# Head 1's hash marks made by ScalarE and the lower bit sums kept in the marks' tile

## What was changed

The lower sums (`minus_lo`) go into rows 64 to 119 of `marks` instead of `bits`. ScalarE makes head 1's marks for the transfers and its query marks (VectorE did), and head 0's second query mark. For head 0, GpSimd copies the first half of q's lower part and VectorE makes the first key mark, the other way round from before. The bit sums of head 0 take each half's upper and lower part together, and the waits of `bit_sums` are moved ahead of the transposes before it.

```diff
@@ -120,7 +120,7 @@
         s_lo = sem("qk_lo_ready")
         s_first = sem("pool_first_parts")
         s_first_a = sem("act_first_parts")
-        s_mk1 = sem("dve_second_query_marks")
+        s_mk1 = sem("act_second_query_marks")
         s_dh = [sem("qk_hi_placed_0"), sem("qk_hi_placed_1")]
         s_dh0 = [sem("first_q_hi_placed_0"), sem("first_q_hi_placed_1")]
         s_dl = [sem("qk_lo_placed_0"), sem("qk_lo_placed_1")]
@@ -171,7 +171,7 @@
             p_low = sb(att, "p_low", [P, DH + P], F32R)
             p_up = sb(att, "p_up", [P, DH + 2 * P], F32R)
             p_up_halves = p_up[:, DH:].rearrange("p (a n) -> p a n", a=2)
-            minus_lo = bits[DH:DH + BITROWS]
+            minus_lo = marks[DH:DH + BITROWS].bitcast(F32)
             q_hh = sb(att, "q_hh", [P, 2, SEQ], F32R)
             q_lm = sb(att, "q_lm", [P, 2, SEQ], F32R)
             k_hl = sb(att, "k_hl", [P, 2, SEQ], F32R)
@@ -593,7 +593,6 @@
                     pool.wait_ge(ldq[s], LOAD * (head + s))
                     if isinstance(i, int) and i == 2:
                         pool.wait_ge(s_first_a, 6)
-                        pool.wait_ge(s_mk0, 1)
                         for half in range(2):
                             pool.wait_ge(s_dh0[half], LOAD)
                     if i >= 2:
@@ -669,12 +668,10 @@
                 pool.wait_ge(s_hi0, 1)
                 pool.wait_ge(s_hi, 1)
                 nc.gpsimd.tensor_copy(k_hm[0:DH, 0], qk_hi[DH:P, 0]).then_inc(s_first, 1)
-                pool.wait_ge(s_first, 1)
-                pool.wait_ge(s_bit, 1)
-                pool.wait_ge(c_first, 16)
-                from_, f, addend = mark_rows(32, 0)
-                nc.gpsimd.tensor_scalar(marks_at(k_hm, 0, 0), from_, f, addend, ALU.mult, ALU.add).then_inc(s_first, 1)
+                pool.wait_ge(s_lo0, 1)
+                nc.gpsimd.tensor_copy(q_lm[0:DH, 0, 0:HALF], qk_lo[0:DH, 0, 0:HALF]).then_inc(s_first, 1)
                 pool.wait_ge(s_first, 2)
+                pool.wait_ge(s_first_a, 3)
                 split_qk(1, 1, 0)
                 split_v(0, 0, 0)
 
@@ -727,8 +724,7 @@
                     upto(s_bit, act, i)
                     if isinstance(i, int) and i == 2:
 
-                        act.wait_ge(s_mk1, 2)
-                        act.wait_ge(s_mk, 1)
+                        act.wait_ge(s_md, MARKED - UNMARKED)
                     nc.scalar.activation(minus_lo, bit_bank()[DH:DH + BITROWS], ACT.Copy,
                                          scale=-1.0).then_inc(s_neg, 1)
 
@@ -745,6 +741,20 @@
                         upto(s_add, act, i - 1)
                     nc.scalar.activation(pv_sb[:, h, 2 * P * k:2 * P * (k + 1)], po[:, :],
                                          ACT.Copy).then_inc(s_pe, 1)
+
+                def query_marks(i, half, done):
+
+                    act.wait_ge(s_bit, i + 1)
+                    from_, f, addend = mark_rows(0, half)
+                    nc.scalar.activation(marks_at(q_lm, i, half), from_, ACT.Identity, bias=addend,
+                                         scale=f).then_inc(done, 1)
+
+                def second_marks():
+
+                    act.wait_ge(s_bit, 2)
+                    rows = slice(0, FIRST_ROWS)
+                    nc.scalar.activation(marks[rows], bits[rows], ACT.Identity, bias=factor[3][rows],
+                                         scale=factor[2][rows]).then_inc(s_mk, 1)
 
                 act.wait_ge(c_sign, 4)
                 halves_of = [slice(0, HALF), slice(HALF, SEQ)]
@@ -768,6 +778,8 @@
                                      scale=f).then_inc(s_first_a, 1)
                 nc.scalar.activation(q_hh[0:DH, 0, HALF:SEQ], qk_hi[0:DH, 0, HALF:SEQ], ACT.Copy).then_inc(s_first_a, 1)
                 nc.scalar.activation(q_lm[0:DH, 0, HALF:SEQ], qk_lo[0:DH, 0, HALF:SEQ], ACT.Copy).then_inc(s_first_a, 1)
+                act.wait_ge(c_rows, 1)
+                query_marks(0, 1, s_first_a)
                 exp(0, 0)
                 exp(0, 1)
 
@@ -785,6 +797,11 @@
                             if p == 1:
                                 lower_sums(i + 2)
                             exp(t, jj + 3)
+                            if first and p == 0:
+                                second_marks()
+                                query_marks(1, 0, s_mk1)
+                            if first and p == 1:
+                                query_marks(1, 1, s_mk1)
                             pv_out(pair_of(t, jj) - 1, i if p else i - 1, h if p else 1 - h, (p - 1) % GROUPS)
                 attention_loop(act, body)
 
@@ -818,7 +835,7 @@
 
                     upto(s_mk, dve, i - 1)
                     if isinstance(i, int) and i == 2:
-                        dve.wait_ge(s_mk1, 2)
+                        dve.wait_ge(s_mk1, 1)
                     nc.vector.tensor_tensor(bits[0:BITROWS], bit_bank()[0:BITROWS], minus_lo,
                                             ALU.is_gt).then_inc(s_bit, 1)
 
@@ -826,29 +843,18 @@
 
                     dve.wait_ge(s_bits, i + 1)
                     if i == 1:
-                        dve.wait_ge(s_mk0, 3)
-                        dve.wait_ge(s_first, 2)
-                        dve.wait_ge(s_first_a, 4)
+                        dve.wait_ge(s_mk0, 2)
+                        dve.wait_ge(s_first_a, 7)
                     nc.vector.tensor_scalar(bits[0:FIRST_ROWS], first_bits[0:FIRST_ROWS], 0.0, None,
                                             ALU.is_gt).then_inc(s_bit, 1)
 
-                def query_marks(i, half):
-
-                    dve.wait_ge(s_bit, i + 1)
-                    from_, f, addend = mark_rows(0, half)
-                    nc.vector.tensor_scalar(marks_at(q_lm, i, half), from_, f, addend, ALU.mult,
-                                            ALU.add).then_inc(s_mk1 if i else s_mk0, 1)
-
                 def mark(i):
                     if not exists(i, NHEAD):
                         return
                     dve.wait_ge(s_bit, i + 1)
-                    second = isinstance(i, int) and i == 1
-                    if not second:
-                        upto(s_md, dve, MARKED * (i - 1) - UNMARKED)
-                    rows = slice(0, FIRST_ROWS if second else BITROWS)
-                    nc.vector.tensor_scalar(marks[rows], bits[rows], factor[2][rows], factor[3][rows], ALU.mult,
-                                            ALU.add).then_inc(s_mk, 1)
+                    upto(s_md, dve, MARKED * (i - 1) - UNMARKED)
+                    nc.vector.tensor_scalar(marks[0:BITROWS], bits[0:BITROWS], factor[2][0:BITROWS],
+                                            factor[3][0:BITROWS], ALU.mult, ALU.add).then_inc(s_mk, 1)
 
                 def row_max(n, j):
 
@@ -875,15 +881,17 @@
                     dve.wait_ge(s_den, i + 1)
                     nc.vector.reciprocal(inv[:, h], inv[:, h]).then_inc(s_inv, 1)
 
-
-                dve.wait_ge(s_lo0, 1)
-                nc.vector.tensor_copy(q_lm[0:DH, 0, 0:HALF], qk_lo[0:DH, 0, 0:HALF]).then_inc(s_mk0, 1)
                 dve.wait_ge(c_rows, 1)
                 dve.wait_ge(c_first, 16)
                 dve.wait_ge(c_both, 3)
                 first_bit(0)
-                for half in range(2):
-                    query_marks(0, half)
+
+                dve.wait_ge(s_bit, 1)
+                dve.wait_ge(c_rows_k, 1)
+                for tile, row in ((k_hm, 32), (q_lm, 0)):
+                    from_, f, addend = mark_rows(row, 0)
+                    nc.vector.tensor_scalar(marks_at(tile, 0, 0), from_, f, addend, ALU.mult,
+                                            ALU.add).then_inc(s_mk0, 1)
                 row_max(0, 0)
                 row_max(1, 1)
                 row_max(2, 0)
@@ -900,18 +908,13 @@
                             probs_lo(t, jj, 0)
                             if start:
                                 first_bit(1)
-                                mark(1)
                             else:
                                 row_max(n + 3, jj + 3)
-                            if first and p == 1:
-                                query_marks(1, 0)
                             if p == 2:
                                 row_sums(i, h)
                             probs_lo(t, jj, 1)
                             probs_lo(t, jj, 2)
                             if p == 1:
-                                if first:
-                                    query_marks(1, 1)
                                 bit(i + 2)
                             row_max(n + 4, jj + 4)
                             if p == 2:
@@ -930,14 +933,13 @@
                         pe.wait_ge(s_lo, 2)
 
                         pe.wait_ge(s_bit, 1)
-                    for half, (ready, cols) in enumerate(zip((s_hi0, s_hi), halves_of)):
+                    for half, (hi, lo, cols) in enumerate(zip((s_hi0, s_hi), (s_lo0, s_lo), halves_of)):
                         if i == 0:
-                            pe.wait_ge(ready, 1)
+                            pe.wait_ge(hi, 1)
```

(15 more changed lines are left out.)

## The computation

```python
q_bits = (einsum('bhsd,dk->bhsk', q, proj) > 0)      # proj: 64 x 6
k_bits = (einsum('bhsd,dk->bhsk', k, proj) > 0)
mask = bucket(q_bits)[:, :, :, None] == bucket(k_bits)[:, :, None, :]
scores = where(mask, q @ k.T / 8, -1e9)
x = softmax(scores) @ v
g = mish(x @ w_in) @ w_out                           # 512 -> 2048 -> 512
h = g @ w2_in                                        # 512 -> 1024
out = layer_norm(h * softmax(h)) * gain @ w2_out     # 1024 -> 512
```

## Where the time went without the edit

| | |
|---|---|
| median of 3 runs | 623.85 us (623.53 to 625.03) |
| the profiled execution's own time | 623.93 us |
| its span in the profile | 621.5 us |
| TensorE matmuls, busy | 613.6 us (99%) |
| VectorE, busy | 453.4 us (73%) |
| ScalarE, busy | 393.5 us (63%) |
| GpSimd, busy | 206.3 us (33%) |
| granted TensorE clock | 1.00 in every slice |
| TensorE busy, 15 to 20 us / 20 to 25 us / 25 to 30 us | 4.35 / 2.79 / 5.00 us |

### Its profile

One profiled execution on the slowest core, in us unless ns is written; L12 is line 12 of the kernel. 1 busy time (PEld: TensorE's weight loads), 2 busy tenths in 40 slices (PEclk: granted clock), 3 DMA queues, 4 the chain that ended last, 5 costly groups with the idle time before them and its releaser, 6 DMA issues.

```text
span 621.5 us, 10327 instructions
## 1 busy us (share of the span) xinstructions
PE 613.6 (99%) x3361; PEld 537.0 (86%) x3361; DVE 453.4 (73%) x849; ACT 393.5 (63%) x730; POOL 206.3 (33%) x189
## 2 busy tenths in 40 slices
PE   9899999999999999999999999999999999999997
PEld 6799999999999987888888888888888888888886
DVE  7999989999899868975575555676666576746562
ACT  7689898989898857654454444565555355445452
POOL 8459789797886620000000000000000132323330
PEclk9999999999999999999999999999999999999999
DMA  7676878767786422320000000011210023231321
GB/s 190 165 180 159 207 203 200 187 159 192 203 196 155 95 67 69 119 69 18 0 1 0 1 1 2 18 51 51 52 53 17 1 68 103 61 93 51 84 69 52
DMA packets 48549, 56.83 MB, mean 91 GB/s; under 512 B 29897, under 2 KB 33153, under 8 KB 48513
## 3 DMA queue, kind: packets, MB, share of 16 engines
q1 hardware_dynamic: 48224, 56.32, 35.2%
q10 hardware_dynamic: 288, 0.06, 0.0%
HBM read 25.29 MB, written 3.19 MB: 46 GB/s over the span
## 4 chain that ended last, share of the span: by engine, by line
PE 97%; DVE 1%; issue 0%; ACT 0%; POOL 0%; ACTq 0%; POOLq 0%
PE pv_out L1046 11%; PE out L1465 11%; PE h L393 11%; PE scores L988 10%; PE probs_t L1020 10%; PE acc L1272 7%; PE acc L1273 7%; PE acc L1274 7%; PE h L374 7%; PE h L375 7%; PE h L376 7%; PE probs_t L956 1%; PE probs_t L1056 1%; PE probs_t L957 1%; DVE pt_lo L865 1%
## 5 line engine op out<-in xcount | busy, mean ns | idle before, releaser
L865 DVE TENSOR_TENSOR pt_lo<-probs_t,pt_hi 128x512 fp32r<-128x512 f32 x144 | 94.1, 681 | 18.8 <-ACT pt_hi L737 18.5
L1317 POOL TENSOR_TENSOR st<-st 128x1 f32<-128x1 f32 x12 | 10.0, 831 | 284.7 <-DVE st L1412 284.7
L1149 ACT ACTIVATE u_sb<-h 128x512 f32<-128x512 f32 x48 | 28.7, 598 | 112.4 <-PE h L376 112.4
L737 ACT ACTIVATE pt_hi<-probs_t 128x512 fp32r<-128x512 f32 x144 | 80.0, 593 | 22.2 <-PE probs_t L1020 22.2
L717 ACT ACTIVATE probs<-held,nmax 128x768 f32<-128x768 f32 x96 | 90.0, 938 | 3.4 <-DVE held L859 2.8
L859 DVE TENSOR_SCALAR_CACHE_REDUCE held<-scores 128x768 f32<-128x768 f32 x96 | 90.6, 945 | 1.4 <-PE scores L988 1.4
L1046 PE MATMUL pv_out<-pt_hi,v_hl 128*128 128x256 f32 x288 | 75.3, 296 | 0.0
L1020 PE MATMUL probs_t<-id_sb,probs 128*128 128x128 f32 x576 | 71.3, 273 | 2.3 <-DVE bits L822 2.2
L1046 PE MATMUL pv_out<-pt_lo,v_hl 128*128 128x256 f32 x288 | 71.4, 282 | 0.0
L1020 PEld LDWEIGHTS probs_t<-id_sb,probs 128*128 128x128 f32 x576 | 65.6, 141 | 5.1 <-DVE bits L822 2.5
L1227 DVE TENSOR_SCALAR u_sb<-u_sb 128x512 f32<-128x512 f32 x48 | 20.5, 426 | 66.5 <-ACT u_sb L1149 66.4
(11 more groups left out here) (143 smaller groups left out, 1501.5 us busy)
## 6 DMA issues: line engine op xcount, KB each, us to landing
w_raw<-in_w SPq DMA_DIRECT2D x16, 512.0 KB, 4.3
qk_raw<-in_qk_t SPq DMA_DIRECT2D x15, 384.0 KB, 5.0
q_hh<-qk_hi SPq DMA_DIRECT2D x30, 192.0 KB, 4.5
w_raw<-in_w SPq DMA_DIRECT2D x16, 256.0 KB, 2.6
v_raw<-in_v SPq DMA_DIRECT2D x16, 192.0 KB, 3.2
moved<-pv_sb SPq DMA_DIRECT2D x16, 192.0 KB, 3.9
inv_all<-inv_rows SPq DMA_DIRECT2D x16, 192.0 KB, 4.4
out<-osb SPq DMA_DIRECT2D x12, 256.0 KB, 2.0
```

What stands on the lines that cost most here:

```text
L737: nc.scalar.activation(blocks(pt_hi, jj, g), bankful(g), ACT.Copy).then_inc(s_ph[g], 1)
L865: nc.vector.tensor_tensor(blocks(pt_lo, jj, g), bankful(g), blocks(pt_hi, jj, g), ALU.subtract).then_inc(s_pl[g], 1)
```

## On the chip

The edit hardly moved the run time (+0.38%).

The changed kernel takes 626.94 us in the median of 5 runs (626.08 to 628.26), the kernel before 624.10 us (623.53 to 625.17, 5 runs): a ratio of 1.0038 with a 95% interval of 1.0023 to 1.0053. It is slower by 2.4 us by that ratio, 2.8 us between the medians. The profiled execution took 626.08 us and spans 623.9 us; TensorE's matmuls are busy for 614.5 us (98%).

What follows compares the result with a forecast made beforehand. TensorE was taken to run without a wait that matters from about 25 us, leaving time only before that. Transposes 2.4 to 3.3 us earlier and at most 0.1 us for head 0: together 2.9 us saved, 620.9 us, range 619.8 to 622.5.

Steps and rivals of the forecast that it cites:

- whatever TensorE's stream gains in the first 25 us reaches the end: TensorE's gain before about 25 us should reach the kernel's end, as VectorE, ScalarE, the loads and the placements follow it.
- GpSimd's earlier split for head 1: In the first stage, GpSimd starts head 1's split about 1 us earlier, and nothing waits for that.
- the lower sums of head 2: ScalarE's sums, freed from head 1's second query mark, start between 19.4 and 20.3 us; the transposes start 2.4 to 3.3 us earlier.
- ScalarE's three extra pieces: About 0.70 us each: two where ScalarE is idle, pushing a copy about 0.3 us; the third delays a copy off the path.
- The exchange of work for head 0: GpSimd and VectorE swap pieces for head 0: worth 0.1 us at most, as TensorE's own passes end at nearly the same time.
- The way to the other side: Marks transfers on ScalarE's in-order path land over 2 us later, and held ScalarE delays later exponentials: gain gone, about 624.5 us.

## Afterwards

### Why the prediction was wrong

**The main cause.** The kernel became 2.4 us slower because TensorE's wait for GpSimd's lower part of q and k was moved from just ahead of the bit sums to ahead of the transposes of the same pair, about 2 us earlier in TensorE's stream. (The lower part is what the bit sums read; `moved` is the tile into which a transfer puts a part of a head's products with the values, for GpSimd to add.) That part comes at the end of a ring, a chain of work over several engines that ends where it began (transposes, ScalarE's copy, VectorE's marks, four marks transfers, the transfer into `moved`, GpSimd's addition, scaling and split), of 27.3 us for two heads, against 26.4 us of TensorE's own work. With the wait alone moved in the kernel before, the time rose from 624.1 to 628.6 us; with everything else of the change kept and the wait put back, it was 620.5 us; with the whole change kept and only the transfer into `moved` issued ahead of two others, which shortens the ring, it was 620.9 us.

**The step that failed.** The forecast of 620.9 us said that whatever TensorE's stream gains in the first 25 us reaches the end, because VectorE, ScalarE, the loads and the placements all follow it. GpSimd is not in that list, and the moved wait is in no term of the sum; of GpSimd's earlier split for head 1 the forecast said that nothing waits for it. That all follow holds for the old place of the wait: with the wait put back there, the kernel kept its earlier start and took 620.5 us. It doesn't hold for the place that the change gives it. The rows to ask were in the trace before: the lower part was ready 1.87 us ahead of the bit sums of head 4 and 0.15 us behind the start of the transposes, and at head 13 1.09 us ahead and 0.93 us behind. A wait with no idle time in front of it looked free to move; how far it was from binding was never measured.

**The size of it.** Where the ring holds, the transposes of the pair with the wait come 193.66 - 166.30 = 27.36 us apart for two heads. In the kernel whose ring was shortened TensorE's two heads take 26.41 us. Some heads still have slack, so the loss is less than 0.95 us for every two heads: at 43 us the changed kernel is 0.8 us behind that one (43.80 against 43.01), at the last such pair 5.1 us (193.66 against 188.59), and the two spans differ by 5.1 us (623.9 and 618.8). TensorE's listed waits for GpSimd sum up to only 3.5 us of it. A part of each gap is not listed, as matmuls are still in flight when it begins: the last matmul before the transposes at 193.66 us starts at 192.61, 1.05 us ahead where 0.18 us is the usual step, and 0.71 us is listed as a wait.

**The start was right in the main.** The forecast put the lower sums of head 2 between 19.4 and 20.3 us, and the transposes 2.4 to 3.3 us earlier; they came at 19.85 us and 2.8 us earlier. It took 2.9 us for the whole; the lead at 32 us is 2.6 us, and with the wait put back the kernel is 3.6 us faster than before by the medians, 2.7 us between the two profiled executions (623.93 and 621.25 us). A little was lost to the moved wait even here: TensorE idled 0.45 us at 16.19 us, where GpSimd's part for head 2 had just come. The forecast that ScalarE's three extra pieces cost nothing on the path held: each took 0.70 us. The exchange of work for head 0, put at a gain of 0.1 us at most, had the wrong sign: the marked scores started at 8.33 instead of 8.09 us, behind a VectorE mark that took 0.95 us. From the start of head 0's bits to the marked scores it is 2.15, 2.31 and 2.71 us in the three traces with the new order, and 1.64 to 1.66 us in the three with the old.

**The way to the other side** was named wrongly as well. It was to be marks transfers landing over 2 us late; the scores that need them started at 19.65 us, 0.33 us earlier than before. With 3% for slower, the forecast held the loss all but excluded, on the ground of the one stage whose rows it had read.

### What to carry to other kernels

A wait moved to an earlier place in the busiest engine's program is a change of its own, to be priced even where the trace shows no idle time at it: take the time at which what it waits for is ready, and subtract it from the time at which the new place is reached. Where what is waited for depends, through other engines, on the waiting engine's own work a turn earlier, the stretch is a ring; compare its length with the engine's own work in one turn, since an earlier start moves both ends and buys nothing: the 2.6 us gained here by 32 us were all lost again. If the ring is the longer, either close it later or shorten it anywhere: taking `moved` two issues forward in its queue was worth as much as putting the wait back.

### What the runs showed of the hardware

One operation, a query or key mark on 12 x 384 elements, took VectorE from 0.47 to 1.45 us, and its end followed GpSimd's. The longest, in the kernel before, started at 21.08 us and ended at 22.53, 0.21 us after a GpSimd subtraction that had run from 20.50 to 22.32. One of 0.77 us in the same kernel ended 0.20 us after the GpSimd piece that it had met, and one of 0.95 us in the changed kernel 0.21 us after. The one of 0.47 us (6.78 to 7.25 us, in the changed kernel) started as a GpSimd piece ended. On ScalarE the same query mark took 0.70 us all three times (0.699 to 0.704), two of them while GpSimd was at work. By the Trainium skill, "SBUF — State Buffer", section "SBUF: two separate sides", VectorE in a two-port mode and GpSimd share a pair of ports under a lock that is held for a whole instruction, while ScalarE never waits for it. The lengths on VectorE and on ScalarE agree with that; no view shows in which mode the marks ran.

The transfer of 192 KB into `moved` took 4.3 us from issue to landing in the median (2.5 to 5.7), with single steps of the queue at 0.33 to 0.79 us: in this ring the order on the queue decided over 0.85 us, and so over 6 us of the whole.
